# Attention and two expert layers on one core: clearing writes move to the dense chunks, shift row ahead of the parts, low rests dealt out anew

### What is the reference?

```python
# B, H, S, D, bits = 2, 8, 768, 64, 6
q_bits, k_bits = (q @ proj > 0), (k @ proj > 0)
mask = bucket(q_bits)[:, :, :, None] == bucket(k_bits)[:, :, None, :]
scores = where(mask, q @ k.T / sqrt(D), -1e9)
attn = exp(scores - max(scores));  attn /= sum(attn) + 1e-9
x = (attn @ v).transpose(0, 2, 1, 3).reshape(1536, 512)
h = x @ w_in;  x = (h * sigmoid(h)) @ w_out          # 512 -> 2048 -> 512
do = x @ w_skip > 0                                  # the others pass through
e = argmax(x @ w_gate);  g = softmax(x @ w_gate)[e]  # 8 experts
out = where(do, x + g * (relu(x @ w1[e]) @ w2[e]), x)
```

### What does the change do?

- The 19 clearing writes leave the attention loop. Chunk 0 of the dense layer has 5 of them, one after each two weight tiles, and chunk 1 has 14, two after each two tiles. `pad_rows` gets memory of its own, which lasts beyond attention. SP no longer waits for the clearing writes between attention and the dense layer; GpSimd's wait for them before the first rows go to the experts stays.
- In SP's order for a pair, the shift row of the next pair's head 0 comes before the five copies of parts of head 1 and not behind them. The load of the next k is issued behind these copies, and q and k have semaphores of their own; ScalarE waits for each before its split.
- In a step of GpSimd the split of q or k comes before the low rest. In steady pairs q's low rows are made in step 0 (before: step 1), k's in step 2 as before. VectorE makes the low rests of steps 2, 3, 4 and 6 (before: 1, 2, 3 and 4), GpSimd those of the other eight.

```diff
-LOW_AT = (2, 3), (1, 2)
+LOW_AT = (2, 3), (0, 2)
-LOW_ON_DVE = (4, 5, 8, 9), (1, 2, 3, 4), (1, 3, 5, 7, 8, 9, 10, 11)
+LOW_ON_DVE = (4, 5, 8, 9), (2, 3, 4, 6), (1, 3, 5, 7, 8, 9, 10, 11)
...
+        pad_rows = sb("pad_rows", [P, ROW])
...
-        pad_rows = sb("pad_rows", [P, ROW], F32, am)
...
@@ SP, attention_loads
                 if after_hp is not None:
-                    load_qk(pair_heads(after_hp, u))
+                    load_q(pair_heads(after_hp, u))
+                lay_shift(p + 1, 1 - u, 0)
                 spread_parts(p + 1, 1 - u, 1)
-                lay_shift(p + 1, 1 - u, 0)
+                if after_hp is not None:
+                    load_k(pair_heads(after_hp, u))
...
-            sp.wait_ge(pads_made, 2)
-            clear_rows(0, PADS_FIRST)
             with sp.Fori(0, PAIRS // 2 - 2) as it:
                 attention_loads(2 * it + 1, 1, it + 1, it + 1)
-                clear_rows(PADS_FIRST + 2 * PADS * it, PADS)
                 attention_loads(2 * it + 2, 0, it + 1, it + 2)
-                clear_rows(PADS_FIRST + 2 * PADS * it + PADS, PADS)
             attention_loads(PAIRS - 3, 1, PAIRS // 2 - 1, PAIRS // 2 - 1)
-            clear_rows(PADS_FIRST + PADS * (PAIRS - 4), PADS)
             attention_loads(PAIRS - 2, 0, PAIRS // 2 - 1, None)
-            clear_rows(PADS_FIRST + PADS * (PAIRS - 3), PADS)
...
             load_wo(1, 1, 1)
-            sp.wait_ge(pads_out, 16 * (E + XTRA))
...
+            sp.wait_ge(pads_made, 2)
             for c in range(NCH):
...
                         early_loads(c, i)
+                        if c == 0:
+                            clear_rows(i - 2, 1)
+                        if c == NCH - 2:
+                            clear_rows(FT // 2 - 3 + 2 * i, 2)
@@ ScalarE, split_high
+                if x == "k" and not (isinstance(p, int) and p == 0):
+                    act.wait_ge(k_in, 16 * p)
                 if x == "q" and not (isinstance(p, int) and p == 0):
-                    act.wait_ge(qk_in, 32 * p)
+                    act.wait_ge(q_in, 16 * p)
@@ GpSimd, pair
                 for s in range(STEPS):
+                    if not last and s in LOW_AT[kind]:
+                        split_low(p + 1, "qk"[LOW_AT[kind].index(s)])
                     if s in LOW_ON_POOL[kind]:
                         low_exponentials(p, s, kind)
-                    if not last and s in LOW_AT[kind]:
-                        split_low(p + 1, "qk"[LOW_AT[kind].index(s)])
```

More of the change, by code:

```diff
@@ L54 @@
 ROWS = (E + XTRA) * P
-PADS = ROWS // P // (PAIRS - 2)
-PADS_FIRST = ROWS // P - PADS * (PAIRS - 2)
 ROW = DM + 2
@@ L310, in build @@
         first_in = sem("first_q_in"), sem("first_k_in")
-        qk_in, v_in = sem("qk_in"), sem("v_in")
+        q_in, k_in, v_in = sem("q_in"), sem("k_in"), sem("v_in")
         feature_in, mask_in, shift_in = ([sem(f"{n}{a}") for a in (0, 1)] for n in ("feature_in", "mask_in", "shift_in"))
@@ L421, in _, with load_q, load_k @@
         def _(sp):
-            def load_qk(head, s=(qk_in, qk_in)):
-                for raw, rows, signal in ((raw_q, q, s[0]), (raw_k, k, s[1])):
-                    sp.dma_start(raw[:], rows[bass.ds(head * D, P), :]).then_inc(signal, 16)
+            def load_q(head, signal=q_in):
+                sp.dma_start(raw_q[:], q[bass.ds(head * D, P), :]).then_inc(signal, 16)
+            def load_k(head, signal=k_in):
+                sp.dma_start(raw_k[:], k[bass.ds(head * D, P), :]).then_inc(signal, 16)
             def load_v(head):
@@ L506, in clear_rows @@
                     sp.dma_start(expert_rows[bass.ds((t0 + t) * P, P), :], pad_rows[:]).then_inc(pads_out, 16)
-            load_qk(0, first_in)
+            load_q(0, first_in[0])
+            load_k(0, first_in[1])
             sp.wait_ge(hi_ready, NX)
@@ L518, in _ @@
             sp.wait_ge(own_features, NX)
-            load_qk(pair_heads(0, 1))
+            load_q(pair_heads(0, 1))
+            load_k(pair_heads(0, 1))
             parts_to(sp, 0, 1)
```

### Where does the old version spend its time?

The page is one execution under the profiler, slowest core; times in us unless marked ns, Lnnn a source line. Parts: engine busy times, 40 slices in busy tenths (PEclk is TensorE's granted clock), DMA queues, the critical chain, the costliest instruction groups (busy, mean ns, idle before and its releaser), DMA issues.

```text
span 647.7 us, 10675 instructions
## 1 busy us (share of the span) xinstructions
PE 622.1 (96%) x3205; PEld 546.7 (84%) x3205; DVE 410.3 (63%) x733; ACT 394.0 (61%) x604; POOL 355.0 (55%) x271
## 2 busy tenths in 40 slices
PE   8799979899999999999999999999999999999996
PEld 6689979798989998888888888888888889889885
DVE  5587848587877784443334777336768448787772
ACT  2568656768787779644445665446656553767761
POOL 5747666868678686365554445554444924322231
PEclk9999979999999999999999999999999989999999
DMA  6675756777778553154436354555445566999710
GB/s 185 169 180 127 166 137 142 188 161 190 186 176 209 124 139 107 48 166 121 127 114 177 122 164 125 162 194 162 130 124 168 189 219 205 403 396 402 276 62 25
DMA packets 75292, 111.17 MB, mean 172 GB/s; under 512 B 12018, under 2 KB 38988, under 8 KB 75261
## 3 DMA queue, kind: packets, MB, share of 16 engines
q1 hardware_dynamic: 73138, 107.10, 56.8%
q0 software_dynamic: 1600, 3.10, 1.3%
q10 hardware_dynamic: 522, 0.59, 0.3%
HBM read 76.58 MB, written 13.45 MB: 139 GB/s over the span
## 4 chain that ended last, share of the span: by engine, by line
PE 50%; issue 23%; POOL 14%; DVE 4%; DMA 4%; ACT 3%; POOLq 1%; SPq 1%; ACTq 0%; DVEq 0%
PE value_ps L786 10%; POOL wo_lo L1861 7%; PE bank L1038 6%; PE bank L864 5%; POOL wi_lo L1857 4%; PE work_ps L735 4%; PE score_ps L761 4%; PE score_ps L768 4%; PE bank L1078 3%; PE bank L1049 3%; DMA q_lm<-shift_rows 3%; POOL probs_lo L1813 2%; DVE half_max L1421 1%; DMA k_hl<-lo_rows 1%; PE bank L1024 1%
## 5 line engine op out<-in xcount | busy, mean ns | idle before, releaser
L1813 POOL TENSOR_TENSOR probs_lo<-probs,probs_hi 128x772 fp32r<-128x772 f32 x60 | 114.9, 1916 | 57.6 <-ACT probs L1163 57.5
L1421 DVE TENSOR_REDUCE half_max<-work_ps 128x1 f32<-128x384 f32 x180 | 97.7, 554 | 31.6 <-PE work_ps L735 27.1
L1154 ACT ACTIVATE probs_hi<-score_ps 128x768 fp32r<-128x768 f32 x96 | 78.0, 813 | 54.5 <-PE score_ps L768 54.2
L1861 POOL TENSOR_TENSOR wo_lo<-raw_rows,wo_hi 128x512 fp32r<-128x512 f32 x48 | 62.1, 1294 | 84.4 <-ACT wo_hi L1230 84.3
L1525 DVE TENSOR_TENSOR gf<-bank,sig 128x512 f32<-128x512 f32 x48 | 33.2, 691 | 97.7 <-ACT sig L1244 97.6
L1244 ACT ACTIVATE sig<-bank 128x512 f32<-128x512 f32 x48 | 28.7, 598 | 102.0 <-PE bank L864 101.9
L1857 POOL TENSOR_TENSOR wi_lo<-raw_rows,wi_hi 128x512 fp32r<-128x512 f32 x48 | 70.0, 1458 | 33.7 <-ACT wi_hi L1186 31.6
L786 PE MATMUL value_ps<-probs_hi,v_hi 128*128 128x386 f32 x192 | 66.6, 347 | 2.5 <-POOL probs_lo L1813 1.4
L761 PE MATMUL score_ps<-q_hh,k_hl 128*128 128x384 f32 x192 | 58.5, 350 | 9.0 <-DMA q_lm<-shift_rows 6.9
L735 PE MATMUL work_ps<-k_mask,q_mask 76*128 76x384 f32 x184 | 64.8, 355 | 2.1 <-DVE half_max L1421 1.6
L786 PE MATMUL value_ps<-probs_lo,v_hi 128*128 128x386 f32 x192 | 66.0, 344 | 0.0
(11 more groups left out here) (241 smaller groups left out, 1441.2 us busy)
## 6 DMA issues: line engine op xcount, KB each, us to landing
w_raw<-in_moe_w SPq DMA_DIRECT2D x8, 2048.0 KB, 12.5
raw_rows<-in_moe_w_in SPq DMA_DIRECT2D x48, 256.0 KB, 2.9
raw_rows<-in_moe_w_out SPq DMA_DIRECT2D x48, 256.0 KB, 2.7
w_raw<-in_moe_w SPq DMA_DIRECT2D x16, 512.0 KB, 3.5
w_more<-in_moe_w SPq DMA_DIRECT2D x4, 2048.0 KB, 12.9
q_hh<-hi_rows SPq DMA_DIRECT2D x32, 192.0 KB, 4.1
expert_rows<-pad_rows SPq DMA_DIRECT2D x19, 257.0 KB, 5.4
raw_q<-in_q SPq DMA_DIRECT2D x8, 384.0 KB, 4.5
```

Source lines behind the costliest of these rows:

```text
L1154: act.activation(probs_hi[s % RING][:, :, 0:HALF], score_ps[s % 2][:, :, 0:HALF], ACT.Exp, scale=float(D) ** -0.5)
L1421: dve.tensor_reduce(half_max[a][:, x, h:h + 1], ps, AX.X, ALU.max).then_inc(work_free, 1)
L1813: pool.tensor_tensor(probs_lo[s % RING][:], full[:], probs_hi[s % RING][:].bitcast(F32), ALU.subtract).then_inc(probs_pool, 1)
L1861: pool.tensor_tensor(wo_lo[:, s, :], raw_out[:, s, :], wo_hi[:, s, :].bitcast(F32), ALU.subtract).then_inc(wo_ready, 1)
```

### How long did it take before?

| what | value |
|---|---|
| time, median of 3 (range) | 645.13 us (644.57 to 646.78) |
| profiled execution: its own time / its span | 649.64 us / 647.7 us |
| busy share: TensorE, VectorE, ScalarE, GpSimd | 96%, 63%, 61%, 55% |
| attention / dense / experts, by the timeline, about | to 262 us / to 525 us / to the end |
| low rest of one step on GpSimd (L1813) / VectorE (L1442) | 1916 ns / 958 ns |
| copy of one part, `q_hh<-hi_rows`, 192 KB, to landing | 4.1 us |
| one clearing write, `expert_rows<-pad_rows`, 257 KB, to landing | 5.4 us |
| weight tile, `raw_rows<-in_moe_w_in`, 256 KB, to landing | 2.9 us |

### What was expected?

TensorE was taken to set the pace in attention, with only its waits to win. From 645.1 us, less 6.9 (shift row) and 1 (VectorE's rests), plus 4 (later work), came 641.2; forecast 641.5 us, range 636.5 to 647.

### Faster or slower?

The edit cost 1.2% of the run time.

| what | before | after |
|---|---|---|
| time, median of 4 (range), same chip | 645.57 us (644.57 to 646.78) | 653.47 us (652.62 to 654.88) |
| ratio, 95% interval | | 1.0124 [1.0097, 1.015] |
| profiled execution: its own time / its span | 649.64 / 647.7 us | 652.62 / 650.4 us |
| dense stage: first `wi_lo` to last `wo_lo` (low parts of the weight tiles) on GpSimd | 255.0 to 519.6 us | 258.7 to 523.3 us |
| rest of one step on GpSimd / VectorE, mean | 1916 / 958 ns | 1912 / 957 ns |

The change makes the kernel 1.24% slower. The dense stage is as long as before, 264.6 us in both (519.6 - 255.0 and 523.3 - 258.7), and what follows it is 1 us shorter (128.1 and 127.1 us to the end of the span). The loss lies in attention, which ends 3.7 us later in the two traces.

A forecast was written before the change was run, and what follows sets the result against it.

The forecast's parts named there:

- The shift row's wait: In attention, TensorE's first score product of a head pair waits for the shift row; all 6.9 us in four waits go.
- The price of the later work: In attention, later parts delay ScalarE, then GpSimd, which splits q before its rest; TensorE loses 0.7 us per pair, about 4.
- VectorE's rests: In attention, of TensorE's 2.2 us of waits for the low rests made by VectorE, 1 us comes off.
- The clearing writes free in the dense chunks: In the dense chunks DMA is half busy and reloads have over 8 us, so 257 KB clearing writes cost nothing.
- The other side: In attention, later parts cost TensorE 2 us in each of six pairs, low clock follows: near 650 us; chance of slower 0.22.

### Why was the prediction wrong?

The forecast was 641.5 us, range 636.5 to 647; the kernel took 653.47 us. The main cause of the slowdown is GpSimd's new work at the start of each steady pair. At three of the six boundaries GpSimd had no gap there before, from the last pair's `xt_lo` to the split of k, 9.5 us at the boundary near 210 us; the change adds the rest of step 1 (1.9 us) and puts the split of q (2.0 us) ahead of the rest of step 0, and TensorE waits 12.7 us for GpSimd's rests where it had waited 1.4 us. With VectorE's new list alone in the kernel before, the time was 1.0215 of before [1.0178, 1.0252]; with VectorE's and GpSimd's work put back and all else of the change kept, it was 1.0035 [0.9996, 1.0074]. In the traces of all eight kernels the dense stage takes 264.4 to 264.7 us; it starts at 255.0 us before, at 256.5 us with that work put back, at 258.7 us after the whole change and at 260.9 us with the new list alone. How a usual execution of the kernel before, 4 us faster than the one traced, spends its time in attention was not measured.

- **The shift row's wait, 6.9 us off.** Right as a mechanism: with the row ahead of the parts TensorE no longer waits for it. Wrong as a gain. With only SP's new order and the moved writes (646.75 us), six waits of 1.1 us for GpSimd's rests, 6.8 us in all, took its place, behind waits of ScalarE for the parts of 11.6 us (7.2 before). How much of these comes from the parts' later start is open, for with the clearing writes moved and nothing else ScalarE waited 11.3 us. In the trace of before, at the two boundaries where TensorE waited 3.2 and 2.2 us for the row, ScalarE also waited 3.0 and 3.4 us for the parts and GpSimd was idle for 3.1 and 2.6 us before its rest; that the row's wait hid the others is a reading of these numbers and was not tested. The 6.9 us was read from a single execution, 4.5 us above the median then known; in the traces of the three other kernels with the row behind the parts it is 8.4, 4.2 and 2.1 us.
- **The price of the later work, 0.7 us in each of six steady pairs, about 4 us.** This is the step that failed. The prediction let ScalarE come late because of the parts, and GpSimd, which splits q ahead of its rest, later still, and charged that at 0.7 us a pair. The six waits are 1.23 to 2.16 us, 11.8 us together. They are not ScalarE's lateness handed on: with SP's order put back ScalarE's wait falls to 3.8 us, and TensorE still waits 11.6 us for GpSimd's rests, up to 2.7 us at a time. The prediction never added up GpSimd's own queue: the rest of step 1, which the new list gives it, was not in the sum at all. The sum also leaves the clock out; it fell to about 0.50 behind three of the six waits.
- **VectorE's rests, 1 us off.** Right in direction: the 2.2 us of waits for them are gone. The new list was not needed for it: with VectorE's old list and the rest of the change kept they are gone too. It relieved VectorE at the cost of the engine that had no time left.
- **The clearing writes free in the dense chunks.** Right: the stage lasts 264.6 us before and after, with the DMA share at 0.58 instead of 0.50 in 380 to 420 us. That they delayed the shift row in attention was wrong: with the writes moved and nothing else the waits for it are 8.4 us. Nor did they do much to the copies of parts: `q_hh<-hi_rows` took 4.1 us to landing before, 3.9 us with the writes moved alone, and 3.0 us with SP's new order as well. With the writes moved alone the kernel took 1.0052 of before [1.0002, 1.0102]; why it would cost anything is not settled.
- **The other side.** The prediction's slower case, stalls of 2 us in each of six pairs and the low clock behind them, at about 650 us, is close to what happened, at 653.47 us, with GpSimd's queue rather than the parts as the main reason and the low clock behind half of the stalls.

On the two-input rest the Trainium skill, "GPSIMD Engine Reference", section 3.1 (Elementwise — side-by-side cycle accounting), gives GpSimd about twice VectorE's time for a two-input add; the trace agrees for this subtraction, 1912 ns against 957 ns.

### What carries over to other kernels?

Before work is dealt to another engine or moved ahead in its queue, add up that engine's queue in the stretch where its results are next needed; GpSimd was 55% busy over the span and without a gap for 9.5 us at the start of three of the six steady pairs. When a wait is taken off the path, look for the wait that may stand behind it: with the shift row's 6.9 us gone and GpSimd's old work kept, 6.8 us of waits for GpSimd came in their place. Splits of a change are not additive: VectorE's new list alone cost 2.15% (1.5% with SP's new order and the moved writes), the split first alone with these 1.0%, all together 1.24%. Each delays the same queue, so that one wait can hide behind the other; that this is why the costs do not add up was not tested.

### What did the runs show of the hardware?

- **The clock after a wait.** Waits of nearly the same length had different sequels: after the wait of 2.16 us that ended at 121.20 us the granted clock was 0.50 (1.2 GHz) in 123 to 125 us, after that of 2.12 us that ended at 154.17 us it was 1.00 (2.4 GHz) in 155 to 157 us. Of the six, those of 1.23, 2.16 and 2.10 us were followed by 0.51, 0.50 and 0.50, two to four us behind their end, and those of 2.08, 2.12 and 2.08 us by 1.00. So their length does not tell them apart; what does was not tried.
- **The spread of one kernel.** In 25 executions on one chip the kernel before took 640.12 to 650.09 us, with mean granted clocks of 0.988 to 0.999 over the span. One trace of such a kernel is one draw: the one read here lay at 649.64 us, and its 6.9 us of waits were taken for the rule.
